# Attention and two MLPs: the first block of x kept on chip, x stored by tiles, and folded weights stored unsplit

**Profile.** One profiled execution on the slowest core, in us unless ns is written; L12 is line 12 of the kernel. 1 busy time (PEld: TensorE's weight loads), 2 busy tenths in 40 slices (PEclk: granted clock), 3 DMA queues, 4 the chain that ended last, 5 costly groups with the idle time before them and its releaser, 6 DMA issues.

```text
span 1117.5 us, 16467 instructions
## 1 busy us (share of the span) xinstructions
PE 1083.3 (97%) x6292; PEld 891.6 (80%) x6292; DVE 712.3 (64%) x995; ACT 582.6 (52%) x960; POOL 169.3 (15%) x136
## 2 busy tenths in 40 slices
PE   7999887998999999999999999999999999999998
PEld 6877775876888888888888888888888888888886
DVE  5279967999999999999998998811112121111211
ACT  4457765766777877867787787512213122221311
POOL 4424543234012122122100100100000000000000
PEclk9999988999999999999999999999999999999999
DMA  9989996112211211120100146320202010020001
GB/s 298 254 220 251 278 253 169 38 39 76 84 56 47 84 56 47 65 76 28 56 38 0 38 151 226 113 76 1 76 0 75 0 38 38 0 75 0 38 1 38
DMA packets 138733, 97.65 MB, mean 87 GB/s; under 512 B 89548, under 2 KB 118220, under 8 KB 137676
## 3 DMA queue, kind: packets, MB, share of 16 engines
q1 hardware_dynamic: 126028, 90.92, 26.7%
q10 hardware_dynamic: 12672, 6.29, 1.9%
HBM read 65.74 MB, written 31.46 MB: 87 GB/s over the span
## 4 chain that ended last, share of the span: by engine, by line
PE 60%; DVE 28%; issue 6%; ACT 4%; DMA 1%; ACTq 1%; SPq 0%; DVEq 0%
PE banks L1236 23%; PE banks L1251 11%; PE banks L1220 9%; PE banks L214 8%; DVE nr L1134 5%; DVE nr L1131 5%; PE banks L711 4%; DVE nr L1138 4%; DVE sq L1114 4%; DVE g_lo L1143 3%; DVE poly L1121 3%; PE banks L730 1%; PE banks L758 1%; DVE poly L1124 1%; DVE probs L642 1%
## 5 line engine op out<-in xcount | busy, mean ns | idle before, releaser
L1220 PE MATMUL banks<-g_hi,weights 128*128 128x512 f32 x768 | 252.4, 390 | 4.5 <-DVE g_lo L1143 4.3
L214 PE MATMUL banks<-x_hi,weights 128*128 128x512 f32 x768 | 251.7, 390 | 0.0
L1236 PE MATMUL banks<-x_hi,weights 128*128 128x512 f32 x768 | 244.2, 389 | 0.0
L1175 DVE TENSOR_TENSOR nr<-habs,banks 128x512 f32<-128x512 f32 x48 | 33.0, 688 | 256.7 <-ACT habs L1066 256.7
L1220 PEld LDWEIGHTS banks<-g_hi,weights 128*128 128x128 f32 x768 | 144.1, 188 | 37.6 <-DVE g_lo L1143 7.4
L1236 PEld LDWEIGHTS banks<-x_hi,weights 128*128 128x128 f32 x768 | 144.1, 188 | 30.0
L214 PEld LDWEIGHTS banks<-x_hi,weights 128*128 128x128 f32 x768 | 144.2, 188 | 29.9
L1066 ACT ACTIVATE habs<-banks 128x512 f32<-128x512 f32 x48 | 28.6, 596 | 245.2 <-PE banks L1236 245.2
L1220 PE MATMUL banks<-g_lo,weights 128*128 128x512 f32 x384 | 149.5, 389 | 0.0
L214 PE MATMUL banks<-x_lo,weights 128*128 128x512 f32 x384 | 149.4, 389 | 0.0
L1236 PE MATMUL banks<-x_lo,weights 128*128 128x512 f32 x384 | 149.4, 389 | 0.0
(11 more groups left out here) (82 smaller groups left out, 1546.8 us busy)
## 6 DMA issues: line engine op xcount, KB each, us to landing
x_raw<-x_transposed_dram SPq DMA_DIRECT2D x12, 1024.0 KB, 5.3
weights<-second_mlp_weights_dram SPq DMA_DIRECT2D x8, 1536.0 KB, 6.3
second_mlp_weights_dram<-split SPq DMA_DIRECT2D x16, 512.0 KB, 3.0
v_sb<-in_v SPq DMA_DIRECT2D x44, 160.0 KB
qk_sb<-in_q SPq DMA_DIRECT2D x24, 256.0 KB, 4.5
x_transposed_dram<-xt_sb ACTq DMA_DIRECT2D x24, 256.0 KB, 4.4
x_transposed_dram<-y_sb SPq DMA_DIRECT2D x6, 1024.0 KB, 4.9
out<-y_sb SPq DMA_DIRECT2D x5, 1024.0 KB, 4.2
```

Source lines behind the costliest of these rows:

```text
L214: last = nc.tensor.matmul(to[:, :], slot[:, m, a, cols], x[:, c, :], start=c == 0 and n == 0, stop=c == KC - 1 and n == 2)
L1220: last = nc.tensor.matmul(bank[4 + c][:, :], slot[:, m, a, cols], g[:, m % G_BUFS, :], start=m == 0 and n == 0, stop=m == SLOTS - 1 and n ...
L1236: last = nc.tensor.matmul(bank[2 * (j % 2) + w][:, :], bslot[:, j, 2 + 2 * w + a, cols], x[:, c, :], start=c == 0 and n == 0, stop=c == KC ...
```

**Timings so far.**

| | before |
|---|---|
| median of three runs | 1119.52 us |
| profiled execution | 1119.28 us |
| its span in the profile | 1117.5 us |
| TensorE (PE) busy | 1083.3 us (97%) |
| VectorE (DVE) busy | 712.3 us (64%) |
| ScalarE (ACT) busy | 582.6 us (52%) |
| GpSimd (POOL) busy | 169.3 us (15%) |
| moved by DMA | 97.65 MB |

**Reference program.**

```python
# attention: chunks of 32 queries, keys from 16 before to 8 after, 8 memory keys
scores = scale * np.matmul(q_c, k_full.transpose(0, 1, 3, 2))
a = softmax(scores); out[:, :, c_start:c_end] = np.matmul(a, v_full)
# first MLP, d_ff 2048
h = x @ w_in
P = a[0] + a[1]*h + a[2]*h**2 + a[3]*h**3
Q = 1.0 + abs(b[0])*abs(h) + abs(b[1])*h**2
x = (P / (Q + 1e-6)) @ w_out
# second MLP, d_ff 1024
out = ((x @ w1) * (x @ w2) @ w3) @ w_out
```

**Patch.**

- The transposed results of the first four tiles go to `x0` on chip and not to DRAM; the first block's split reads `x0`, and the load of that block is gone. Its x_hi is made at the end of tiles 18 and 19, and its x_lo on VectorE after tiles 19 and 20 (before: 18 and 19).
- `x0` takes room of slots 12 and 13, so the weights of slots 12 to 15 are loaded and split in the first block (before: 14 and 15), one piece per slot step (before: every second step). Two slots' weights are split during the fold (before: four).
- `xT` and `x2T` hold x by tiles of 128 tokens: 512 numbers of one partition and tile lie together.
- The pieces of w1 and w2 are split in blocks 1 to 4 (before: 0 to 3).
- The folded weights are stored in DRAM whole (256 KB a row block, before 512 KB). They are loaded behind all slots of the second MLP, through three buffers, and split by ScalarE and VectorE at the start of that MLP.

```diff
-KEPT = 14
-EARLY = 4
+KEPT = 12
+EARLY = 2
+AHEAD = BLK // P
...
+WF_BUFS = 3
...
         def store_wf(i):
-            sp.wait_ge(wf_split, i + 1)
-            sp.dma_start(bweights[i, :, 0:2 * BLK], f32(wf[:, i % 2, :, :].rearrange("p a b -> p (a b)")))\
-                .then_inc(wf_stored[i % 2], 16)
+            sp.wait_ge(wf_copied, i + 1)
+            sp.dma_start(bweights[i, :, 0:BLK], wf[:, i % 2, :]).then_inc(wf_stored[i % 2], 16)
...
-            if t == TILES - TPB - 4:
-
-                sp.wait_ge(turned, 1 + TURNED * (2 * B - 2) + PAIRS)
-                sp.wait_ge(xt_stored[0], 16 * 3)
-                sp.wait_ge(xt_stored[1], 16 * 3)
-                sp.dma_start(x_raw[:, :, :], xT[:, :, 0:BLK]).then_inc(x_loaded, 16)
...
+        def keep_xT(pos):
+
+            act.wait_ge(pv_done, pos + 1)
+            nc.scalar.activation(x0[:, pos, :, :].rearrange("p a c -> p (a c)"), bank[6][:, :], ACT.Copy)\
+                .then_inc(xt_ready, 1)
...
-            act.dma_start(xT[:, :, bass.ds(b * S + pos * P, P)], xt_sb[:, pos % 2, :, :])\
+            act.dma_start(by_tile(xT)[:, bass.ds(b * TPB + pos, 1), :],
+                         xt_sb[:, pos % 2, :, :].rearrange("p a c -> p (a c)").unsqueeze(1))\
                 .then_inc(xt_stored[pos % 2], 16)
...
-            if last and pos == 0:
-                act.wait_ge(x_loaded, 16)
-                act.wait_ge(turned, 1 + TURNED * (2 * B - 1))
-            if last and pos < 2:
-                x_his(range(2 * pos, 2 * pos + 2))
...
+            if last and pos == 0:
+                act.wait_ge(xt_ready, 1 + AHEAD)
+                act.wait_ge(turned, 1 + TURNED * (2 * B - 1))
+            if last and pos < 2:
+                x_his(range(2 * pos, 2 * pos + 2))
...
-            if t in (TILES - 6, TILES - 5):
-                x_los(2 * (t - TILES + 6))
+            if t in (TILES - 5, TILES - 4):
+                x_los(2 * (t - TILES + 5))
...
+        for j in range(JS):
+            if j >= WF_BUFS:
+                sp.wait_ge(wf_lo_ready, j - WF_BUFS + 1)
+            sp.dma_start(stage[:, j % WF_BUFS, :], bweights[j, :, 0:BLK]).then_inc(wf_loaded[j % WF_BUFS], 16)
         store_x2(NBLK - 1)
...
         for t in range(LATE, LATE + REST):
             m, w = sh.late(t)
-            pool.wait_ge(g_lo_ready, 2 * (t - LATE) + 2)
+            pool.wait_ge(g_lo_ready, t - LATE + 1)
             sh.split_weights(pool, weights, ones, 2 * EARLY + t, EARLY + t // 2 + 1, m, w)
...
-                pool.wait_ge(g_lo_ready, i * SLOTS + 3 * n + 3)
+                pool.wait_ge(g_lo_ready, (i + 1) * SLOTS + 3 * n + 3)
...
+        def wf_hi(j):
+            act.wait_ge(wf_loaded[j % WF_BUFS], j // WF_BUFS * 16 + 16)
+            act.wait_ge(slot_loaded[j], 16)
+            nc.scalar.activation(bslot[:, j, 0, :], stage[:, j % WF_BUFS, :], ACT.Copy).then_inc(wf_hi_ready, 1)
+
+        for j in range(WF_BUFS):
+            wf_hi(j)
         copy_a(0, 0)
-        copy_y(NBLK - 1)
+        copy_x2(NBLK - 1)
         c_his(0, 0)
+        for j in range(WF_BUFS, JS):
+            wf_hi(j)
         step_b(0, 0)
...
             pe.wait_ge(c_lo_ready, i * JS + j + 1)
+            pe.wait_ge(wf_lo_ready, j + 1)
```

More of the change, by code:

```diff
@@ L155, in __init__ @@
         self.raw_hi_ready, self.raw_split = sem("slot_hi_ready"), sem("slot_split")
-        self.x_raw = place("x_raw", [P, KC, BLK])
+        self.x_raw = place("x_raw", [P, BLK // P, KC, P])
         self.x_hi = place("x_hi", [P, KC, BLK], F32R)
@@ L159, in __init__ @@
         self.y_sb = place("y_sb", [P, KC, BLK])
+        self.x_next = self.y_sb[:, :, :].rearrange("p a b -> p (a b)").rearrange("p (t k c) -> p t k c", t=BLK // P, k=KC)
         self.coef = tail("coef", [P, 8])
@@ L193, in split_weights, with by_tile, in_tiles @@
         pool.tensor_tensor(out=lo, in0=self.raw[:, w, :], in1=f32(hi), op=ALU.subtract).then_inc(self.raw_split, 1)
+def by_tile(ap):
+    return ap.rearrange("p k t -> p (k t)").rearrange("p (t c) -> p t c", c=DM)
+def in_tiles(ap):
+    return ap.rearrange("p (t c) -> p t c", c=P)
 def slot_after(i, m, n):
@@ L223, in attention_and_weights @@
                           xT, bweights, weights, base, work, banks, bank, sh):
-    x_raw, x_hi, x_lo, coef = sh.x_raw, sh.x_hi, sh.x_lo, sh.coef
+    x_hi, x_lo, coef = sh.x_hi, sh.x_lo, sh.coef
     x_loaded, coef_loaded, x_hi_ready = sh.x_loaded, sh.coef_loaded, sh.x_hi_ready
@@ L243, in attention_and_weights @@
     w3t_lo = fold("w3t_lo", [P, 2, F2], F32R)
-    wf = fold("wf", [P, 2, 2, DM], F32R)
+    wf = fold("wf", [P, 2, DM])
     top = Place(nc, base + KEPT * 4 * BLK * 4, base + SLOTS * 4 * BLK * 4)
@@ L248, in attention_and_weights @@
     pT = top("pT", [P, H, P])
+    x0 = top("x0", [P, AHEAD, KC, P])
     memk_sb = pT[0:B * MEM, 0:KC, :].rearrange("p a c -> p (a c)")
@@ L275, in attention_and_weights @@
     w3_hi_ready, w3_split = sem("w3_hi_ready"), sem("w3_split")
-    folded, wf_hi_ready, wf_split = sem("folded"), sem("wf_hi_ready"), sem("wf_split")
+    folded, wf_copied = sem("folded"), sem("wf_copied")
     q_loaded, k_loaded, memk_loaded = sem2("q_loaded"), sem2("k_loaded"), sem("memk_loaded")
@@ L357, in _ @@
             sp.sem_inc(xt_stored[u], 16)
+        sp.sem_inc(x_loaded, 16)
         load_w3(0)
@@ L451, in x_lo_odd @@
             pool.wait_ge(x_hi_ready, c + 1)
-            pool.tensor_tensor(out=x_lo[:, c, :], in0=x_raw[:, c, :], in1=f32(x_hi[:, c, :]),
+            pool.tensor_tensor(out=in_tiles(x_lo[:, c, :]), in0=x0[:, :, c, :], in1=in_tiles(f32(x_hi[:, c, :])),
                                op=ALU.subtract).then_inc(sh.x_lo_pool, 1)
@@ L477, in w3_hi, with copy_wf @@
                     .then_inc(w3_hi_ready, 1)
-        def wf_hi(i):
+        def copy_wf(i):
             act.wait_ge(folded, i + 1)
             act.wait_ge(wf_stored[i % 2], i // 2 * 16 + 16)
-            nc.scalar.activation(wf[:, i % 2, 0, :], bank[4 + i % 2][:, :], ACT.Copy).then_inc(wf_hi_ready, 1)
+            nc.scalar.activation(wf[:, i % 2, :], bank[4 + i % 2][:, :], ACT.Copy).then_inc(wf_copied, 1)
         def copy_mem():
@@ L511, in copy_pT @@
                                      bank[4 + half][0:KEYS, :], ACT.Copy).then_inc(pT_ready, 1)
+        def keep_xT(pos):
+            act.wait_ge(pv_done, pos + 1)
+            nc.scalar.activation(x0[:, pos, :, :].rearrange("p a c -> p (a c)"), bank[6][:, :], ACT.Copy)\
+                .then_inc(xt_ready, 1)
         def copy_xT(b, pos):
             act.wait_ge(pv_done, TPB * b + pos + 1)
-            act.wait_ge(xt_stored[pos % 2], (b * (TPB // 2) + pos // 2) * 16 + 16)
+            act.wait_ge(xt_stored[pos % 2], (b * (TPB // 2) + pos // 2 - AHEAD // 2) * 16 + 16)
             nc.scalar.activation(xt_sb[:, pos % 2, :, :].rearrange("p a c -> p (a c)"), bank[6][:, :], ACT.Copy)\
@@ L538, in _ @@
                 copy_turned(0, n // TURNED, n % TURNED)
-            wf_hi(i)
+            copy_wf(i)
         exp(0, 1)
@@ L546, in x_his, with tile_step @@
             for c in cs:
-                nc.scalar.activation(x_hi[:, c, :], x_raw[:, c, :], ACT.Copy).then_inc(x_hi_ready, 1)
-        def tile_step(b, pos, last=False):
+                nc.scalar.activation(in_tiles(x_hi[:, c, :]), x0[:, :, c, :], ACT.Copy).then_inc(x_hi_ready, 1)
+        def tile_step(b, pos, last=False, keep=False):
             copy_pT(b, pos)
-            if last and pos == 0:
-                act.wait_ge(x_loaded, 16)
-                act.wait_ge(turned, 1 + TURNED * (2 * B - 1))
-            if last and pos < 2:
-                x_his(range(2 * pos, 2 * pos + 2))
             if not last:
@@ L560, in tile_step @@
                 exp(*after(b, pos, 2))
-            copy_xT(b, pos)
+            if keep:
+                keep_xT(pos)
+            else:
+                copy_xT(b, pos)
             if not last:
@@ L564, in tile_step @@
                     copy_turned(b + 1, pos // 3, c)
-            store_x(b, pos)
-        with act.Fori(0, B - 1) as b:
+            if not keep:
+                store_x(b, pos)
+            if last and pos == 0:
[3 more added lines that the diff above has]
+                x_his(range(2 * pos, 2 * pos + 2))
+        for pos in range(TPB):
+            tile_step(0, pos, keep=pos < AHEAD)
+        with act.Fori(1, B - 1) as b:
             for pos in range(TPB):
@@ L598, in w3_lo @@
                                         in1=f32(w3t_hi[:, i % 2, part]), op=ALU.subtract).then_inc(w3_split, 1)
[L600 to L603, removed]
         def score_bank(u):
@@ L667, in _ @@
                 tile_step(0, 0)
-            wf_lo(i)
         def coefficients():
@@ L683, in x_los @@
             dve.wait_ge(x_hi_ready, c + 1)
-            nc.vector.tensor_tensor(out=x_lo[:, c, :], in0=x_raw[:, c, :], in1=f32(x_hi[:, c, :]),
+            nc.vector.tensor_tensor(out=in_tiles(x_lo[:, c, :]), in0=x0[:, :, c, :], in1=in_tiles(f32(x_hi[:, c, :])),
```

(72 more changed lines are left out.)

**Forecast.** VectorE's softmax chain bounds attention; TensorE bounds both MLPs, except the first block, where it waits for VectorE's g_lo. Sum: 1119.5 - 9 (attention) + 2 (bunched splits) + 1 (ring) = 1113.5 us, range 1105 to 1120.5 us.

**Effect.** The kernel now needs 0.59% less time.

The kernel after took 1112.49 us (median of four runs, 1111.9 to 1113.16) beside 1119.9 us (1117.95 to 1120.58): a ratio of 0.9941, 95% interval 0.9927 to 0.9956, or 7.4 us less. Timed again in later rounds beside 19 runs of the kernel before, it took 1115.41 us beside 1119.93 us, ratio 0.9959 (0.9947 to 0.9970), or 4.5 us less. So the change makes the kernel faster by 0.4 to 0.6%. The kernel before took 1117.89 us in one set of rounds and 1119.93 us in another, so times of different rounds are compared by their ratios to it. The profiled execution after took 1111.9 us, with a span of 1110.1 us (before 1117.5 us).

The account below looks back on a forecast made before the run.

Parts of the forecast that it names:

- VectorE's waits for x_hi: Near the end of attention: VectorE stood 8.3 us in two waits for x_hi; 6 us of them would be won.
- The v load that came late, and the low clock: Near the end of attention: a v load of 3.62 us on the chain and TensorE's low clock, together 3 us won.
- These two together: End of attention: the x_hi waits (6 us) plus v load and low clock (3 us), 9 us earlier into the first MLP.
- The split weights bunched in the first block: First MLP's first block: GpSimd splits a piece every slot step, lengthening VectorE's work, about 1.7 us a piece; 2 us added.
- The ring of three for the folded weights: Start of the second MLP: eight folded weights split behind three buffers; most fits under TensorE's work, 1 us does not.
- The shorter fold: Fold stage: its shorter work lies under a full TensorE and gives nothing.
- The strongest way to the other side: Attention's end: VectorE's tile chain limits, only 2 us won, splits and ring cost 5 us: 1122.5 us; slower by over 0.2%: 0.18.

**Why the prediction was right in its sum and wrong in two reasons.**

The prediction was 1113.5 us with 1105 to 1120.5 us, a gain of 6 us; the time was 1112.49 us, 7.4 us less than the kernel before, and in the later rounds 1115.41 us, 4.5 us less. Point by point:

- **VectorE's waits for x_hi (ScalarE's rounded part of the first block of x, from which VectorE makes the rest, x_lo), 8.3 us in the kernel before, with 6 us to win: the size held for the whole change, the reason failed.** The step that failed was "which ScalarE makes from a block of x that was stored, loaded again and had to arrive". The load had landed by 163.7 us, 3.4 us before x_hi was made. ScalarE made x_hi behind its copies of tile 18's transposed softmax weights, and VectorE came to x_lo right after its part of tile 18, with nothing else to do in its order. The main cause of the gain is the order: x_lo stands one tile later in VectorE's queue, and x_hi at the end of ScalarE's tile step. With this order undone alone in the kernel after, it took 1119.02 us beside 1117.89 us for the kernel before, and the whole gain was gone (two waits of 3.19 and 3.25 us were back, with no load left to wait for); with this order alone in the kernel before, it took 1114.62 us, 3.7 us less by the ratio, and the wait fell from 8.3 to 2.7 us. The prediction named the later x_lo, but as one of three changes with equal standing; dropping the load without it gains nothing. The Trainium skill, in the page "PSUM — Partial Sum Buffer", section "Engine vs sequencer instructions", says that the queues of ScalarE, VectorE and GpSimd are strict FIFO. The traces agree: in the kernel before VectorE stood 5.09 us in front of x_lo, and its maximum for the next tile followed at 168.63 us, only behind it.
- **The v load that came late, and the low clock, with 3 us to win from the dropped load and stores of x: not borne out.** In the kernel before, the v that TensorE waited 1.78 us for landed at 155.69 us and was on its way from 152.07 us on, while the load of x was issued only at 155.16 us. TensorE's wait for v in attention was 8.0 us in a profile of the kernel after in later rounds, without any load of x, and nothing in the kernel before with only the order changed, which has it. With a 1 MB load (of other data, which nobody uses) put back in its place in SyncE's queue, the kernel after took 1115.75 us beside 1117.89 us for the kernel before. This is a ratio of 0.9976, 1.9 to 3.9 us more than the kernel after with its ratios of 0.9941 and 0.9959, but the interval (0.9959 to 0.9994) overlaps that of the second; and TensorE waited 0.42 us for a v behind it. So the load may cost something, and how is open; the four dropped stores were not tried by themselves. Of the clock: its shortfall in 150 to 180 us is (0.22 + 0.12 + 0.34) x 10 = 6.8 us before and (0.01 + 0.16) x 10 = 1.7 us in the first profile of after, but 3.3 us in the second, and 3.5 us with the load put back. TensorE had waited for probs around the fall in 170 to 180 us in both kernels, 4.89 us in one piece before and 2.85 us after. What the clock alone is worth was not tried.
- **These two together, 9 us earlier into the first MLP: within what was measured.** Attention ended 10.5 us earlier in the first profile of after and 5.3 us earlier in the second, beside one profile of the kernel before. That 6 and 3 add up to a number between these is in part luck, as the reason of each was another.
- **The split weights bunched in the first block, +2 us: right.** From the last PV to the first copy of block 0's result it is 94.0 us in both profiles that have the splits at every second step, and 95.8 us in all six with one at every step: 1.8 us. TensorE's wait for what VectorE makes in this MLP (g_lo) grew from 4.3 to 5.9 us. Both profiles have eight pieces, sixteen GpSimd passes, in this stretch, so the total did stay. The mechanism is seen in the rows of VectorE, where the same two instructions take 1.46 and 1.67 us in the steps in which GpSimd splits, and 0.61 and 0.70 us in others: 1.8 us for a piece. The prediction had 1.7 us, from the first of the two alone, counted twice; one pass of a piece falls on each. That the spacing of the splits is what costs the 1.8 us of the block was argued and not tried by itself. From the chain of the kernel after, and from GpSimd's timeline:

```profile
187.32 0.61 DVE nr L1181
187.96 0.70 DVE nr L1184
...
198.73 1.46 DVE nr L1181
200.21 1.67 DVE nr L1184
```

```profile
198.15 1.48 POOL L193 TENSOR_TENSOR weights<-raw_w,ones 128x512 fp32r<-128x512 f32 x1 [3.40 <-DVE g_lo L1193]
199.71 1.61 POOL L196 TENSOR_TENSOR weights<-raw_w,weights 128x512 fp32r<-128x512 f32 x1
```

  The Trainium skill, in "SBUF — State Buffer", section "Who interferes with whom", states that a VectorE instruction with two SBUF inputs contends with a GpSimd instruction that reads SBUF. Both of these have two such inputs (sq and rq, nr and rq), GpSimd's split reads raw weights, and the rows agree.
- **The ring of three for the folded weights, +1 us: mis-sized, no cost can be seen.** The second MLP takes the same time up to its last copies within 0.1 us, and with the folded weights stored split as before the kernel took 1115.36 us beside 1115.41 us. TensorE is full while ScalarE and VectorE split. From the windows of the kernel after, one at the start of the second MLP:

```profile
720.00:730.00 10.00, 10.00 (x46) 8.29 (x45) 5.17 (x8) 3.99 (x8) 0.00 (x0) 1.00 0.48 168
```

- **The shorter fold gives nothing: right.** The first PV starts at 74.4 us in both.
- **The strongest way to the other side, that VectorE's chain of tiles limits the end of attention, so that the freed waits reappear there and the kernel takes 1122.5 us: it did not come.** TensorE's wait for probs in the whole execution is 10.6 us after and 10.9 us before, so it did not fall much either, but its longest piece fell from 4.9 to 2.8 us, and VectorE was busy 17.4 of the 20 us from 160 to 180 us instead of 11.0.

What stays open: the shares do not add up exactly. With the order alone in the kernel before it gains 3.7 us; with the order taken out of the kernel after it loses 5.8 to 7.8 us. Without the new order the rest of the change gains nothing (ratio 1.0011, 0.9995 to 1.0026), where 1.9 to 3.9 us for the load, if it costs that, less 1.8 us for the first block and 0.5 us for the later ones, would leave between a loss of 0.4 us and a gain of 1.6 us. That one wait hides part of the other would fit, but so would the spread of the executions, and neither was tried by itself.

**What to carry to other kernels.**

When an engine with an in-order queue waits for another, look at what the producer did just before it produced, not only at what it needs as data: if it had no idle time there, moving the consumer's instruction a step later in its own queue can be worth more than fetching the data sooner, and it is a change of a few lines. Before a late transfer is put down to another one, look which of the two was issued first, and whether it is late in a second profile as well: here the late v was ahead of the load that was blamed for it. Background work on GpSimd beside a VectorE that sets the pace of the stage lengthens VectorE's instructions, and its spacing may count as well as its sum; the second was not tried by itself. Where one engine is full, as TensorE in the second MLP, work that moved to the idle ones cost nothing that could be seen here.

**What the runs showed of the hardware that was not expected.**

A store in pieces of 512 bytes rather than 2048 bytes (10560 packets on ScalarE's queue in place of 2880, for 5.24 MB) made no difference to the time: 1113.32 us with a ratio of 0.9957, beside 0.9941 and 0.9959. The queue's share of the 16 DMA engines rose only from 1.3 to 1.6% of the span.

The same kernel's executions spread by 3.2 us (ten runs, 1113.75 to 1116.94 us). In the two profiled ones the last PV lies 5.2 us apart (190.0 and 195.2 us), and behind it the time to the first copy of block 0's result is the same 95.8 us. So the spread seen in the profiles arises in attention, and not in the MLPs. The DMA engines have a share of about 1.0 there, and TensorE waited 8.0 us for v in the longer one and not at all in the other.
